# The softmax epsilon as a column of the probabilities, and the first batch's routing operations in other attention steps

**Profiler page.** One profiled execution on the slowest core, in us unless ns is written; L12 is line 12 of the kernel. 1 busy time (PEld: TensorE's weight loads), 2 busy tenths in 40 slices (PEclk: granted clock), 3 DMA queues, 4 the chain that ended last, 5 costly groups with the idle time before them and its releaser, 6 DMA issues.

```text
span 587.3 us, 9670 instructions
## 1 busy us (share of the span) xinstructions
PE 567.3 (97%) x2921; PEld 469.0 (80%) x2922; DVE 333.2 (57%) x829; ACT 252.3 (43%) x469; POOL 186.2 (32%) x196
## 2 busy tenths in 40 slices
PE   4899999999999999999999999999999999999995
PEld 3688887788888888888788888888888888888784
DVE  5577778869436551212366459845749467493700
ACT  3577776972245452212344454533434233341500
POOL 4462225104251002000004133123856484563311
PEclk9899999999999999999999999999999999999998
DMA  7876668523477643111156523412111121100100
GB/s 181 174 209 150 167 166 266 168 73 127 119 121 256 222 147 102 44 46 36 57 176 191 156 71 93 140 37 107 37 36 40 33 72 36 37 1 0 73 36 36
DMA packets 80873, 62.22 MB, mean 106 GB/s; under 512 B 46768, under 2 KB 65600, under 8 KB 80832
## 3 DMA queue, kind: packets, MB, share of 16 engines
q1 hardware_dynamic: 71664, 44.62, 28.0%
q10 hardware_dynamic: 6176, 8.67, 5.0%
q0 software_dynamic: 2992, 8.42, 3.8%
HBM read 49.62 MB, written 12.07 MB: 105 GB/s over the span
## 4 chain that ended last, share of the span: by engine, by line
PE 90%; DVE 3%; issue 2%; ACT 2%; DMA 2%; SPq 1%; POOLq 0%; ACTq 0%; POOL 0%; DVEq 0%
PE ps L1036 7%; PE ps L1037 6%; PE ps L1035 6%; PE ps L974 5%; PE ps L976 5%; PE ps L975 5%; PE ps L829 4%; PE ps L871 4%; PE ps L831 4%; PE ps L873 4%; PE ps L830 4%; PE ps L872 4%; PE ps L738 4%; PE ps L964 4%; PE ps L966 4%; PE ps L965 4%
## 5 line engine op out<-in xcount | busy, mean ns | idle before, releaser
L1037 PE MATMUL ps<-xops,wops 128*128 128x512 f32 x168 | 65.4, 389 | 0.0
L1036 PE MATMUL ps<-xops,wops 128*128 128x512 f32 x168 | 65.4, 389 | 0.0
L1035 PE MATMUL ps<-xops,wops 128*128 128x512 f32 x168 | 65.4, 389 | 0.0
L597 POOL TENSOR_TENSOR x2in<-x2in,sorted__53 128x512 f32<-128x512 f32 x12 | 13.8, 1146 | 133.6 <-DMA x2in<-y_sorted 132.9
L829 PE MATMUL ps<-wx,xT 128*128 (+1 forms) x112 | 45.3, 405 | 0.0
L871 PE MATMUL ps<-wx,hT 128*128 (+1 forms) x112 | 44.9, 401 | 0.4 <-DVE hT L1588 0.4
L831 PE MATMUL ps<-wx,xT 128*128 (+1 forms) x112 | 43.9, 392 | 0.0
L873 PE MATMUL ps<-wx,hT 128*128 (+1 forms) x112 | 43.9, 392 | 0.0
L872 PE MATMUL ps<-wx,hT 128*128 (+1 forms) x112 | 43.8, 391 | 0.0
L830 PE MATMUL ps<-wx,xT 128*128 (+1 forms) x112 | 43.8, 391 | 0.0
L1169 ACT CAST hT<-ps 128x512 fp32r<-128x512 f32 x28 | 15.2, 590 | 64.5 <-PE ps L848 64.3
(11 more groups left out here) (277 smaller groups left out, 1408.7 us busy)
## 6 DMA issues: line engine op xcount, KB each, us to landing
raw<-in_moe_w_dram SPq DMA_DIRECT2D x24, 512.0 KB, 5.2
xin<-x_in_slots ACTq DMA_DIRECT2D x16, 256.0 KB, 2.7
y_sorted<-ysb ACTq DMA_DIRECT2D x14, 256.0 KB, 2.0
vm<-in_v_dram SPq DMA_DIRECT2D x16, 192.0 KB, 3.7
raw<-in_moe_w_gate_dram SPq DMA_DIRECT2D x12, 256.0 KB, 3.1
raw<-in_moe_w_val_dram SPq DMA_DIRECT2D x12, 256.0 KB, 3.5
raw<-in_moe_w_out_dram SPq DMA_DIRECT2D x12, 256.0 KB, 3.8
x2in<-y_sorted SPq DMA_DIRECT2D x12, 256.0 KB, 3.4
```

The lines of the kernel that those rows point to most:

```text
L1035: mm(o, wh, xh, start=(fresh and kk == 0), stop=False, skip_group_check=True)
L1036: mm(o, wh, xl, start=False, stop=False, skip_group_check=True)
L1037: last = mm(o, wl, xh, start=False, stop=(ends and kk == 1), skip_group_check=True)
```

**Old kernel.**

| | before |
|---|---|
| median of 3 runs | 589.89 us (588.96 to 591.11) |
| the profiled execution | 589.18 us, its span 587.3 us |
| TensorE busy | 567.3 us (97%) |
| VectorE busy | 333.2 us (57%) |
| ScalarE busy | 252.3 us (43%) |
| GpSimd busy | 186.2 us (32%) |
| chain of waits, by engine | TensorE 90%, VectorE 3%, ScalarE 2%, DMA 2% |

**Computes.**

```python
# attention: B, H, S, D = 2, 8, 768, 64; 24 blocks of 32 keys, window 16
k_sum = k.reshape(B, H, nb, block, D).max(axis=3)
v_sum = v.reshape(B, H, nb, block, D).mean(axis=3)
scores_all = np.concatenate([local scores within the window, block scores + log(32)], axis=-1)
a = np.exp(scores_all - np.max(scores_all, axis=-1, keepdims=True))
a = a / (np.sum(a, axis=-1, keepdims=True) + 1e-09)
x = np.matmul(a, np.concatenate([v, v_sum], axis=2))   # -> [1536 tokens, 512]
# layer 2: top 1 of 8 experts
logits = x @ w_gate + modality_bias[modality_id]
e_idx = np.argmax(logits, axis=1)
out[e_idx == e] = gate_w * (np.maximum(x @ w1[e], 0) @ w2[e])
# layer 3: silu(x @ w_gate) * (x @ w_val) @ w_out
```

**Change tried.** The addition of 1e-9 to the sum, an operation of VectorE in each step, goes: the reciprocal reads the sum from PSUM. Instead the first padding column of the probabilities holds 1e-9 in place of zero, and the ones in the values add it to the sum. The best expert is found after step 33 (it was 32), the choice and the first expert's name after 34 (33), the placing of the first expert's rows after 39 (37), their order after 41 (38), and the head rows after 43 (39). The slots of the rows are found inside step 36, between the masking and the copy of the turned queries, not after that copy.

```diff
-            nc.gpsimd.memset(pr[:, :, :, COLS:PADC], 0.0).then_inc(zero_filled, 1)
-            pool.wait_ge(zero_filled, 3)
+            nc.gpsimd.memset(pr[:, :, :, COLS:COLS + 1], EPS).then_inc(zero_filled, 1)
+            nc.gpsimd.memset(pr[:, :, :, COLS + 1:PADC], 0.0).then_inc(zero_filled, 1)
+            pool.wait_ge(zero_filled, 4)
...
-                V.tensor_scalar(den[:, r % 2, :], both[:, :, D:DS].rearrange("p h d -> p (h d)"), 1e-9, None, ALU.add).then_inc(den_added, 1)
-                dve.wait_ge(den_added, r + 1)
-                V.reciprocal(rden[:, r % 2, :], den[:, r % 2, :]).then_inc(den_ready, 1)
+                V.reciprocal(rden[:, r % 2, :], both[:, :, D:DS].rearrange("p h d -> p (h d)")).then_inc(den_ready, 1)
...
-            def step(n, first=None):
+            def step(n, first=None, between=None):
...
+                if between:
+                    between()
                 if n == 1:
                     copy_q(1, 1, 0)
...
                 elif n == EXTRA_RANKS + 1:
-                    step(n, take_first)
-                    find_xslots(0)
+                    step(n, take_first, lambda: find_xslots(0))
                 else:
                     step(n)
-                if n == 32:
+                if n == 33:
                     find_best(0)
-                elif n == 33:
+                elif n == 34:
                     choose(0)
                     name_first()
-                elif n == EXTRA_RANKS + 2:
+                elif n == EXTRA_RANKS + 4:
                     place_first()
-                elif n == EXTRA_RANKS + 3:
+                elif n == EXTRA_RANKS + 6:
                     order_first()
-                elif n == EXTRA_RANKS + 4:
+                elif n == EXTRA_RANKS + 8:
                     find_head_rows()
```

More of the change, by code:

```diff
@@ L44 @@
 DS = D + 1
+EPS = 1e-9
 KEY0 = [min(max(P * t - WINDOW, 0), S - KEYS) for t in range(TQ)]
@@ L190, in build @@
         smin, at = place("smin", at, [P, 3, 2], F32)
-        den, at = place("den", at, [P, 2, 2], F32)
         rden, at = place("rden", at, [P, 2, 2], F32)
@@ L306, in build @@
         probs_turned, pT_copied = sem("probs_turned"), sem("pT_copied")
-        den_added, den_ready, pv_done, x_ready = sem("den_added"), sem("den_ready"), sem("pv_done"), sem("x_ready")
+        den_ready, pv_done, x_ready = sem("den_ready"), sem("pv_done"), sem("x_ready")
         logits_done = sem("logits_done")
@@ L530, in _ @@
             nc.gpsimd.memset(zeros[:], 0.0).then_inc(zero_filled, 1)
-            pool.wait_ge(zero_filled, 4)
+            pool.wait_ge(zero_filled, 5)
             sum_parts(1, 1)
@@ L1107, in step @@
                     if n == 0:
-                        act.wait_ge(zero_filled, 3)
+                        act.wait_ge(zero_filled, 4)
                     for hh in range(2):
```

**Effect.** New time over old: 0.9963, so close to no change.

| | before | after |
|---|---|---|
| median of 22 runs each, on the same chip | 589.46 us | 587.40 us |
| ratio after / before | | 0.9963 (95% interval 0.9949 to 0.9977) |
| the profiled execution | 589.18 us, span 587.3 us | 587.62 us, span 585.8 us |
| VectorE busy | 333.2 us, 829 instructions | 326.8 us, 781 instructions |
| ScalarE busy | 252.3 us | 251.7 us |

What follows compares the result with a forecast made beforehand. VectorE was taken to fall behind TensorE's pace in attention steps with routing, with ScalarE the next bound. Gains of 0.3 us near 87 us and 2.3 us after it made 2.6 us: 589.9 - 2.6 = 587.3 us, range 585.3 to 589.8.

Steps and rivals of the forecast that it cites:

- Where the time would be found: Attention steps where VectorE also does routing: score products spaced above 1.86 us, about 3.9 us to be won.
- The crowded start: Near 87 us, where the later one-hot now holds the rank products: 0.3 us expected to be won.
- The later steps: Routing steps after the one near 87 us: 2.3 us of 3.3 us won, until ScalarE becomes the bound.
- In most steps this is slack and worth nothing: Removing the 0.20 us addition from 48 steps, 9.6 us of VectorE, wins nothing in most; it counts near 100 us.
- An earlier hand-over should reach the end: From 140 us on TensorE is busy throughout, so the 2.6 us won in attention should shorten the whole kernel.
- The way to the other side: Later one-hot stops TensorE about 1 us at rank products, routing still delays ScalarE: 590.9 us; chance of slower 0.05.

**Why the prediction was nearly right.**

It gave 587.3 us, a gain of 2.6 us, with 0.63 for faster by over 0.3%; the kernel takes 587.40 us where the kernel before takes 589.46, a gain of 2.06 us or 0.37% (0.23 to 0.51%). That the time fits within 0.1 us is luck: the gain was put 0.5 us too high, and the kernel before, taken at 589.9 us from three runs, 0.4 us too high as well.

**The main cause.** VectorE was late in a few attention steps in which it also computed the routing, and the change takes work out of just those steps, so that ScalarE and TensorE get theirs earlier. In the kernel before, ScalarE waited 3.9 us for VectorE's minima between 84 and 122 us, and in the changed kernel not at all. Steps 34 to 47 of the attention fell from 30.94 to 29.21 us, and in a second trace of each from 30.96 to 28.95 us; steps 7 to 34 gave 0.26 and 0.33 us more. That is 1.99 and 2.34 us on TensorE's path, against 2.06 us between the medians of 22 runs. Two runs with one part each show the shares: with the epsilon column alone, steps 34 to 47 took 30.03 us (0.91 us won); with the routing operations moved alone, 29.52 us (1.42 us won). Which of the moved operations counts most, no run separates.

**Where the time would be found: right.** The prediction read it off the spacing of the score products, 2.78 and 3.29 us for the worst two steps against 1.86 us for an undisturbed one, and those two fell to 1.85 and 2.58 us.

**The crowded start, 0.3 us expected: right.** The two steps around the rank products fell from 3.04 and 2.94 to 2.86 and 2.79 us, 0.33 us in all. The one-hot that comes a step later has a price there, as foreseen. With the routing moved alone the rank products waited 0.6 us for it and the step took 3.12 us; the column takes 0.26 us off that and covers it.

**The later steps, 2.3 of 3.3 us expected: too much.** The two worst steps gave 0.93 + 0.71 us; with a little elsewhere, less 0.25 us in one trace, it came to 1.4 and 1.7 us in the two pairs. The mechanism named was the right one, that ScalarE becomes the bound; the term was mis-sized. The 3.3 us were an excess of 0.9 and 1.4 us in the two worst steps and 0.5 us in each of the next two, and the prediction doesn't say in which the missing 1.0 us would stay. The next two, 2.59 and 2.32 us long, did not move at all: ScalarE was busy 2.54 and 2.29 us of them already before the change, so no relief of VectorE could reach them. That leaves exactly the 2.3 us of the worst two, and the second of these gave half of its 1.4 us. There ScalarE had been busy 3.22 of 3.29 us, since it made up for the step before, in which it had waited for VectorE and been busy only 1.70 of 2.78 us. With VectorE on time this went away, but ScalarE's own work of 2.53 us stayed, and the step could not fall below 2.58 us. A run with ScalarE's weight halves cut from 512 to 64 columns shows that it was the bound: these three steps fell from 2.58, 2.59 and 2.32 us to 2.20, 2.24 and 1.95 us. With ScalarE's own 2.5 us as the floor of that step, the term would have been 0.9 + 0.8 = 1.7 us, as an estimate from these traces.

**"In most steps this is slack and worth nothing": not quite.** The last of each group of six steps became 0.06 us shorter, 1.99 to 1.93 us, and four of these make up the 0.26 us between steps 7 and 34. It is the column's doing, as the run with the column alone has the 57.02 us and the run without it 57.29. ScalarE, which has the copies of the next keys in those steps, starts earlier behind a faster VectorE: its exponentials begin 1.34 us ahead of the score product of that last step (1.35 us in some steps) in every trace with the column, and 1.28 us ahead in every trace without it, and from there its pauses sum to 0.05 us up to the next score product.

**"An earlier hand-over should reach the end", as TensorE is busy throughout from 140 us on: held in the medians, and was not to be seen in one pair of traces.** The spans of the first pair differ by 1.5 us, and the parts don't fit: 1.3 us at the start, 2.0 us in the attention, 1.8 us lost later. The second traces show that the first and last of these vary from run to run by as much. The kernel before, unchanged, began its step 7 at 27.52 us in one trace and at 26.14 us in the other, with TensorE's granted clock at 0.50 from 18 to 20 us in the first alone; and from the last score product to its end it took 471.55 us in one and 474.1 us in the other. A spread of 2.5 us in a part that the change doesn't touch is more than the whole effect. Whether the change itself makes some of the later stops more likely stays open: one in the last layer stands at 0.5 to 0.8 us in both traces of the changed kernel and in those with one part of it, and at nil and 1.63 us in the two of the kernel before.

**The way to the other side** was that the one-hot would stop TensorE by 1 us and ScalarE would be delayed as before. The stop was 0.4 us in the changed kernel, and ScalarE's wait for VectorE was gone.

**What to carry to other kernels.**

A helper engine with 40% of its time idle can still set the pace in a handful of steps. Lay the distance between the starts of one recurring product beside that of an undisturbed step in the same place of the pattern, and ask of every long step which engine is saturated in it. Two steps in which ScalarE was the saturated one did not move when VectorE was relieved. A third, 3.29 us long, fell only to the 2.58 us that ScalarE needs for its own work there, because part of its load had been pushed in from the step before. So cut the busy times at the starts of the steps, and take the other engines' own work, without what a late step pushed in, as the floor. Moving small operations by a few steps won more here (1.42 us) than deleting one from every step (0.91 us in the same steps), and the two do not add up (1.73 us), since either one alone already wins part of the same step. Where an effect is smaller than the spread of one stage, compare the distances within the stage that was changed; from step 34 to 47 they repeated within 0.02 us for the kernel before and 0.26 us for the changed one, while a later part of the kernel before, from step 47 to its end, varied by 2.5 us.

**What the runs showed of the hardware.**

The reciprocal of two numbers for each partition took 166 ns (median of 48) with its source in SBUF and 164 ns with its source in PSUM, so reading the sum straight from the accumulator cost VectorE nothing: from the start of the first of these operations to the start of the multiplication behind them it took 0.39 us before and 0.20 us after (medians of 48). The Trainium skill ("Perfetto Trace Analysis", section "Optimizing Scalar/DVE Operations") gives VectorE a higher data-access overhead for each instruction on PSUM (about 125 ns) than on SBUF (about 60 ns), as engine-busy time, and says that a profiled instruction shows about twice that. These two profiled durations, whose destination is SBUF both times, show no such difference, and the measurement decides.

TensorE stood for 0.6 us at 170.8 us in one trace of the changed kernel and for 0.55 us at 172.6 us in one of the kernel before, without a wait that the trace names, and in neither kernel's other trace; what it is stays open. One load of a 256 KB block of w_out took 4.6 us in the first trace of the changed kernel, ahead of a stop of TensorE of 0.63 us in the last layer. The stop in the same place was 1.63 us in the second trace of the kernel before, behind a load of 5.6 us, and nil in its first.
